# Expert MLP of an mLSTM block: up products four tiles ahead of the down products

**Profiler page.** One profiled execution on the slowest core, in us unless ns is written; L12 is line 12 of the kernel. 1 busy time (PEld: TensorE's weight loads), 2 busy tenths in 40 slices (PEclk: granted clock), 3 DMA queues, 4 the chain that ended last, 5 costly groups with the idle time before them and its releaser, 6 DMA issues.

```text
span 655.9 us, 10040 instructions
## 1 busy us (share of the span) xinstructions
PE 634.8 (97%) x3799; PEld 539.9 (82%) x3799; DVE 217.9 (33%) x408; ACT 166.4 (25%) x338; POOL 191.5 (29%) x182
## 2 busy tenths in 40 slices
PE   6899989999999999998999999999999999999997
PEld 2677768888788888886899998989899899989987
DVE  7345654333622242224131322313132222213222
ACT  6446642231322232223111111111111111111111
POOL 1368837818900000005810008600068000000000
PEclk9579999999999999999999999999999999999999
DMA  8646511302300000001300002300013000001011
GB/s 247 175 129 171 145 51 48 90 28 64 97 16 1 0 0 0 0 0 37 109 32 0 0 0 85 92 0 0 0 48 96 0 0 0 0 0 40 0 40 40
DMA packets 19816, 30.85 MB, mean 47 GB/s; under 512 B 3440, under 2 KB 12656, under 8 KB 19792
## 3 DMA queue, kind: packets, MB, share of 16 engines
q1 hardware_dynamic: 19664, 30.50, 15.8%
q10 hardware_dynamic: 128, 0.03, 0.0%
HBM read 28.43 MB, written 1.97 MB: 46 GB/s over the span
## 4 chain that ended last, share of the span: by engine, by line
PE 91%; DVE 4%; issue 2%; DMA 1%; ACT 1%; SPq 1%; DVEq 0%; ACTq 0%
PE bank L536 47%; PE bank L621 9%; PE bank L620 9%; PE bank L619 9%; PE bank L578 4%; PE bank L572 4%; PE bank L575 3%; PE bank L402 2%; PE bank L431 2%; PE bank L441 2%; DMA tok<-o_gate 1%; DVE mem L838 1%; DVE qd L830 1%; DVE pr L823 1%; PE bank L505 0%
## 5 line engine op out<-in xcount | busy, mean ns | idle before, releaser
L536 PE MATMUL bank<-xx,wab 128*128 (+1 forms) x960 | 236.2, 395 | 1.3 <-DVE xx L847 1.3
L536 PEld LDWEIGHTS bank<-xx,wab 128*128 128x128 f32 x960 | 178.2, 188 | 41.4 <-DVE xx L847 1.6
L942 DVE SCALAR_TENSOR_TENSOR act_l<-bank,act_h 128x512 fp32r<-128x512 f32 x96 | 66.3, 691 | 242.6 <-ACT act_h L739 242.5
L739 ACT ACTIVATE act_h<-bank 128x512 fp32r<-128x512 f32 x96 | 57.5, 599 | 288.1 <-PE bank L536 288.1
L536 PE MATMUL bank<-xx,ex 128*128 x384 | 95.9, 395 | 0.0
L296 POOL TENSOR_TENSOR wab<-raw,zeros 128x768 fp32r<-128x768 f32 (+2 forms) x32 | 40.3, 1260 | 189.3 <-PE bank L578 120.9
L536 PEld LDWEIGHTS bank<-xx,ex 128*128 128x128 f32 x384 | 71.3, 190 | 13.1
L619 PE MATMUL bank<-ex,act_h 128*128 128x320 f32 x192 | 59.4, 309 | 3.3 <-DVE act_l L942 3.3
L902 DVE TENSOR_TENSOR prod<-prod,bank 128x512 f32<-128x512 f32 x36 | 24.7, 686 | 105.4 <-PE bank L536 105.3
L621 PE MATMUL bank<-ex,act_l 128*128 128x320 f32 x192 | 59.7, 311 | 0.0
L620 PE MATMUL bank<-ex,act_h 128*128 128x320 f32 x192 | 59.6, 310 | 0.0
(11 more groups left out here) (113 smaller groups left out, 650.6 us busy)
## 6 DMA issues: line engine op xcount, KB each, us to landing
raw<-w SPq DMA_DIRECT2D x16, 320.0 KB, 2.9
raw<-w SPq DMA_DIRECT2D x16, 256.0 KB, 2.7
nat_s<-nat SPq DMA_DIRECT2D x12, 324.0 KB, 4.2
qk_s<-qk SPq DMA_DIRECT2D x24, 160.0 KB
raw<-w SPq DMA_DIRECT2D x16, 128.0 KB, 2.7
tok<-o_gate SPq DMA_DIRECT2D x3, 640.0 KB, 5.4
raw<-w_out SPq DMA_DIRECT2D x6, 320.0 KB, 3.0
raw<-w_a SPq DMA_DIRECT2D x4, 384.0 KB, 4.6
```

The costliest lines, as they stand in the source:

```text
L536: last = nc.tensor.matmul(psum, a, b, start=start and i == 0, stop=stop and i == len(passes) - 1)
L739: nc.scalar.activation(act_h[:, f % 2, :], bank[f % 4][:, :], ACT.Relu).then_inc(hh_ready, 1)
L942: nc.vector.scalar_tensor_tensor(act_l[:, f % 2, :], bank[f % 4][:, :], 0.0, act_h[:, f % 2, :].bitcast(F32), ALU.max, ALU.subtract).then_ ...
```

**Old kernel.**

| | us |
|---|---|
| median of 3 runs | 657.98 |
| lowest and highest run | 655.34, 661.18 |
| profiled execution | 657.67 |
| its span | 655.9 |
| TensorE busy | 634.8 (97%) |
| VectorE, ScalarE, GpSimd busy | 217.9, 166.4, 191.5 |
| mean granted TensorE clock | 0.982 |

**Reference program.**

```python
attn_out = _attn_ref(**attn_kwargs)            # 2 batches, 8 heads, 768 steps, 40 values per head
x = attn_out.transpose(0, 2, 1, 3).reshape(1536, 320)
x = ((x @ w_a) * (x @ w_b)) @ w_out            # 320 -> 1536 -> 320
p = domain_probs / (domain_probs.sum(-1, keepdims=True) + 1e-09)
for e in range(4):                             # 4 experts, all of them for every token
    h = np.maximum(x @ w1[e], 0.0)             # 320 -> 1024
    out += p[:, e:e + 1] * (h @ w2[e])         # 1024 -> 320
```

**Patch.** TensorE's order in a block becomes: up 0 to up 3, down 0, up 4, down 1, up 5, down 2, up 6, down 3, up 7, and then down 4 to down 7. Up tiles are in their PSUM banks four at a time. With two buffers for `act_h`, relu of tile f overwrites what down product f - 2 reads. That product now stands behind up tile f, so ScalarE also waits for it, on a new semaphore `h_read` that TensorE raises at the end of down products 0 to 5. The number of matmuls and of all other working instructions stays the same.

```diff
+AHEAD = 4
...
                     if f == EFT - 1:
                         last.then_inc(y_ready if i < TPB - 1 else block_done, 1)
+                if f < EFT - 2:
+                    last.then_inc(h_read, 1)
...
                     with pe.Fori(0, NBLK) as t:
                         pe.wait_ge(x2_ready, t + 1)
-                        expert_up(u, e, t, 0)
-                        for f in range(1, EFT):
+                        for f in range(AHEAD):
                             expert_up(u, e, t, f)
-                            if f == 1:
-                                pe.wait_ge(x2_read, NBLK)
-                            expert_down(u, e, t, f - 1)
-                        expert_down(u, e, t, EFT - 1)
+                        pe.wait_ge(x2_read, NBLK)
+                        for f in range(EFT):
+                            expert_down(u, e, t, f)
+                            if f + AHEAD < EFT:
+                                expert_up(u, e, t, f + AHEAD)
...
                         act.wait_ge(h_ready, EFT * NBLK * e + (EFT * t + f + 1))
+                        if f >= 2:
+                            act.wait_ge(h_read, (EFT - 2) * NBLK * e + ((EFT - 2) * t + f - 1))
                         nc.scalar.activation(act_h[:, f % 2, :], bank[f % 4][:, :], ACT.Relu).then_inc(hh_ready, 1)
```

More of the change, by code:

```diff
@@ L168, in _build @@
         rest_copied, rest_ready, rest_hi = sem("rest_copied"), sem("rest_ready"), sem("rest_hi")
-        p_step, h_ready, hh_ready, hl_ready = sem("p_step"), sem("h_ready"), sem("hh_ready"), sem("hl_ready")
+        p_step, h_ready, h_read, hh_ready, hl_ready = sem("p_step"), sem("h_ready"), sem("h_read"), sem("hh_ready"), sem("hl_ready")
         y_ready, acc_ready, acc_clear = sem("y_ready"), sem("acc_ready"), sem("acc_clear")
```

**Predicted.** TensorE was taken as the bound, with one wait and a low clock in the first expert block: 657.67 - 5.0 + 0.5 = 653.2 us, plus 0.3 for the median gives 653.5 (-0.7%), range 650.8 to 657.6.

**Effect.** Run time went down by 0.91%.

| | before | changed |
|---|---|---|
| median of 16 runs | 656.69 us | 651.70 us |
| lowest and highest | 651.72, 663.15 | 645.27, 655.62 |
| profiled execution's span | 655.9 us | 650.0 us |

The ratio is 0.9909 (95% interval 0.9884 to 0.9934): 0.9% faster, 6.0 us. Six more runs of the changed kernel on another occasion gave 0.9907 (0.9876 to 0.9938).

What follows compares the result with a forecast made beforehand.

Steps and rivals of the forecast that it cites:

- ScalarE's new wait: End of each block, ahead of down product 6: a slip of 0.04 us, 0.5 us over 12 blocks (0 to 4.3).
- What bounds the kernel, and where the gain is: TensorE, 97% busy, bounds; expert stage loses only at the first down product's 3.3 us wait and the low clock behind.
- Size of that loss, 5.11 us: First expert block: 3.44 us idle plus 1.67 us of low clock, by difference from a quiet block.
- The tie at the first down product, 0.1 us: First block: weight load needed and ready within 0.02 us, so all 3.44 us idle goes but for 0.1 us.
- Fewer changes between up and down: Every block: five changes from up to down instead of seven, 0.06 us a block at best, booked as nothing.
- Increments at nothing: Every block: six new increments ride on matmuls and cost nothing; the skill's price would make 1.9 us for 72.
- The step behind the sum: Whole kernel: a change of -0.7% counts as within 1%, which a measurement can't tell from no change; chance 0.73.
- A: End of each block: the wait costs 0.36 us in place of 0.04, giving 657.3 us, no gain left; 10%.
- B: Ahead of down product 6 in each block: short waits lower the clock, price 24.4 us, giving 677; 5%.
- C: Expert stage: the wait goes but a spell of the low clock comes all the same, giving 655.2 us; 9%.
- D: First block: VectorE's subtractions get longer while TensorE streams, leaving the wait unfilled; 655.5 us at half the wait; 6%.
- E: All blocks: more won than seen (fewer up-down changes), 650.5 us, or the measurement falls on that side; 14%.

Runs made afterwards that it cites:

- the filled wait: Kernel before, lead of two kept, with 14 idle matmuls ahead of the first block's first down product; median 656.56 us against 656.6, ratio 0.9959.
- the tighter wait: Changed kernel, with ScalarE waiting for the down product one tile back in place of two; median 711.95 us against 657.08 before, ratio 1.0822.

**Why the prediction was right in its mechanism, and what was off.**

Two steps failed. One term of the sum, 0.5 us for ScalarE's new wait, was mis-sized: it measured 0. And the step from the sum to the forecast took a change of 0.7% for one that a measurement can't tell from none.

- **What bounds the kernel, and where the gain is**: right. One wait of TensorE and the low clock behind it. Its block by itself gave the gain, all others together 0.3 us.
- **Size of that loss, 5.11 us**: the first block lost 5.15. The split of 3.44 for the wait and 1.67 for the clock is close to what the filled wait showed (3.5 and 1.6). What I did not allow for is that the clock part was read from one execution. In another one the same block took 35.04 us, so that there the loss is 6.3.
- **The tie at the first down product, 0.1 us**: 0. Tiles 0 to 3 took 7.28 us, not 7.33, so the weight load was wanted 0.06 us before it could go, where I had it within 0.02. The matmul behind it still started on time.
- **ScalarE's new wait, 0.5 us (0 to 4.3)**: mis-sized, 0. The lag of 0.20 us from TensorE to ScalarE, the one I chose over VectorE's 0.52, was right. The chain measured by itself takes 1.68 us from matmul to matmul against a cover of 1.76. I had compared 1.65 with 1.61 for the weight load and booked the difference as a slip. The link that was wrong is the last, from VectorE's end to the load: 0.13, read at the first down product of a block, where the tighter wait shows 0.05 at the end of a block. With it the load can leave after 1.57 us, ahead of the 1.61, and in the changed kernel it leaves at 1.61 (352.55 to 354.16).
- **Fewer changes between up and down, booked at nothing**: 0.05 us in each block with ex0, 0.24 in the five undisturbed ones; those with wab take 0.01 to 0.02 more each. 0.2 in all.
- **Increments at nothing**: neither the increments nor the second wait has a cost that the runs can show, while the two lengths of the wab blocks hide anything below some 0.5 us. A price of 1.9 us for the 72 increments would have stood out in the stage, which was 0.3 us longer with them alone than before.
- **The sum**: -4.5 us forecast, -5.3 in the traces, -6.0 by the ratio (4.3 to 7.6). The sum was low by the 0.6 us of costs that did not come and the 0.2 that I had left out. The time, 651.7, was in the range. It lies 1.8 us below the forecast of 653.5, and 1.3 of these are no merit or fault of the working: the median of before, taken from three runs as 657.98, is 656.69 over sixteen.
- **The step behind the sum** failed as well: that a change of 0.7% "counts as within 1%" and is no change that a measurement can tell. The spread of single runs (655.34 to 661.18) is no measure of that. Sixteen runs each put the interval at a quarter of a per cent on either side, and 0.9% stands well clear of it. The likeliest case was a gain, and its working said so; it should have been stated as one.
- **Rivals**: A (an expensive wait at the end of each block) and B (short waits lower the clock) did not occur. C (the low spell only moves) did not: the clock is 1.00 from 39.1 us of the span to the last matmul. D (VectorE held up by the streaming matmuls): L921 took 1.69 us against 1.66, act_l of tile 0 began 0.04 us later within the block, and no matmul started later for it. E, a gain of over 1%, lies inside the interval but has no mechanism in the traces.

**What to carry to other kernels.**

A kernel whose bound engine is 97% busy can still hold a gain in a single place; look at the borders between stages, where the helpers have work of the old stage to finish before they can feed the new one. Put work there that needs nothing from them, and count what comes behind the wait as well, for a third of this loss was the low clock that followed it. When a new wait is covered by only one piece of work, work out the chain from start to start of the same kind of instruction; here 0.08 us decided between no cost and a cost in each of twelve blocks.

**What the runs showed of the hardware beyond that.**

Most of the difference between runs of one kernel is the clock in the attention stage. The first 50 us of two executions of the changed kernel, one with a span of 643.3 us and one with 650.0, in this order:

```profile
0.00:50.00 50.00, 39.12 (x480) 27.76 (x487) 32.01 (x94) 31.65 (x81) 27.77 (x37) 1.00 0.71 208
```

```profile
0.00:50.00 50.00, 41.13 (x395) 28.87 (x395) 27.86 (x80) 27.30 (x67) 21.56 (x31) 0.80 0.61 182
```

At full clock it gets through 480 matmuls, else through 395. In ten of the thirteen profiled executions the low level came for a spell there, of 13.7 to 27.3 us, and in three it did not come at all. A run's mean granted clock goes with its time: of the sixteen runs of the changed kernel the four at 0.984 took 651.7 to 654.2 us, the three at 0.992 took 648.4 to 649.4, and the one at 1.000 took 645.27. The spread by this, some 9 us, is larger than the change's 5.3 us, and the block lengths in a trace resolve what the medians of a dozen runs do not.

The fall of the clock in the expert stage came with waits of 3.2 to 3.4 us and never with waits of 1.3 to 1.5 us. Four executions have such a long wait besides that of before, and all of them showed it, in two before the wait had ended and in three 0.3 to 1.2 us after. The low spell lasted 3.4 us in four of the five and 6.8 in one. Where between these the limit lies was not tried.
